# Forward powers only, fewer clears, a split first load, and r scaled ahead of the state's k in a recurrent attention with two MLPs behind it

### What is the reference?

```
state = 0                                   # (4, 8, 48, 48), for 768 steps t:
  y[t]  = r[t] @ (state + (u * k[t]) x v[t])
  state = w * state + k[t] x v[t]
x = y as (3072, 384)
out = sum over 4 experts of p_e * (relu(x @ w1[e]) @ w2[e])      # 384 -> 1024 -> 384
h = out @ w_in;  result = (h * cos(h)) @ w_out                   # 384 -> 2048 -> 384
```

### Which lines change?

Only `pw_up` is built by doubling; its first half (64 powers) is signalled ahead of the last step. ScalarE reads it backwards where `pw_dn` was read, and makes all of `pw_dn` by one reversed copy. Of the buffers for scaled k only the parts that no later scaling writes are cleared; VectorE clears the half of `a_sb[1]` with which TensorE warms up. The first load comes in two parts, k and the r of the heads first. The transposes for `pw_nat` move behind the levels and quad of group 0, and GpSimd waits for them between group 0's r and the loop; in the loop it scales the r of group q+1 and then the `k_st` of group q. The warming products of group 0 are half as wide. In the level products the contraction is over 112 rows instead of 128. The array of r and k lies in memory as 5 x 128 rows of 2 KB instead of 128 rows of 10 KB.

```diff
-        K_T, R_T, K_N = range(3)
-        BLOCKS = slice(3, 5)
+        K_T, R_T, K_N = 0, 3, 4
+        BLOCKS = slice(1, 3)
+        FRONT = slice(0, 3)
+        BACK = slice(3, 5)
...
+        def unused(t, b):
+
+            return t[0:PR, :, :].rearrange("p a c -> p (a c)").rearrange("p (n t i) -> p n t i", t=2, i=b)[:, :, 1, :]
...
-                sp.dma_start(rk[q][:, :, :], rk_groups[4 * c + q, :, :, :]).then_inc(rk_in[q], 16)
+                sp.dma_start(rk[q][:, :, :], rk_groups[4 * c + q, :, :, :].rearrange("z p f -> p z f")
+                             ).then_inc(rk_in[q], 16)
...
-            load_rk(0, 0, free=True)
+            first = rk_groups[0, :, :, :].rearrange("z p f -> p z f")
+            sp.dma_start(rk[0][:, FRONT, :], first[:, FRONT, :]).then_inc(front_in, 16)
+            sp.dma_start(rk[0][:, BACK, :], first[:, BACK, :]).then_inc(rk_in[0], 16)
...
-            for t in k_sc[NL:]:
-                nc.gpsimd.memset(t[:, :, :], 0.0).then_inc(cleared, 1)
+            for lev, b in enumerate(LEVELS):
+                nc.gpsimd.memset(unused(k_sc[NL + lev], b), 0.0).then_inc(cleared, 1)
...
-            def front(c, q):
+            def scale_r(c, q):
                 c, q = c + q // Q, q % Q
-                g = rk[q]
-                pool.wait_ge(rk_in[q], 16 * (c + 1))
+                if isinstance(c, int) and c == 0 and q == 0:
+                    pool.wait_ge(front_in, 16)
+                else:
+                    pool.wait_ge(rk_in[q], 16 * (c + 1))
...
-                if isinstance(c, int) and c == NC - 1:
-                    return
-                if isinstance(c, int) and c == 0 and q == 0:
-                    pool.wait_ge(nat_done, 1)
+            def state_k(c, q):
+                g = rk[q]
+                pool.wait_ge(rk_in[q], 16 * (c + 1))
...
-            front(0, 0)
+            scale_r(0, 0)
+            pool.wait_ge(nat_done, 1)
             with pool.Fori(0, NC - 1) as c:
-                for q in range(1, Q + 1):
-                    front(c, q)
+                for q in range(Q):
+                    scale_r(c, q + 1)
+                    state_k(c, q)
             for q in range(1, Q):
-                front(NC - 1, q)
+                scale_r(NC - 1, q)
...
-            for i in (1, 0):
-                for t in (a_sb[i], a_half[i]):
-                    nc.scalar.activation(t[:, :, :], half_pi[:, 0:1].unsqueeze(2).broadcast_to([128, 2 * B, t.shape[2]]),
-                                         ACT.Copy, scale=0.0).then_inc(cleared_a, 1)
+            for t in (a_sb[1][:, B:2 * B, :], a_half[1][:, :, :], a_sb[0][:, :, :], a_half[0][:, :, :]):
+                nc.scalar.activation(t, half_pi[:, 0:1].unsqueeze(2).broadcast_to([128, t.shape[1], t.shape[2]]),
+                                     ACT.Copy, scale=0.0).then_inc(cleared_a, 1)
             act.wait_ge(tables, 1)
-            nc.scalar.activation(ps_dn, pw_dn[:, :, HC:C], ACT.Copy).then_inc(in_bank, 1)
+            nc.scalar.activation(ps_dn, pw_up[:, :, HC - 1::-1], ACT.Copy).then_inc(in_bank, 1)
             nc.scalar.activation(ps_up, pw_up[:, :, 0:QUAD], ACT.Copy).then_inc(in_bank, 1)
-            nc.scalar.activation(ps_mix[:, :, 0:QUAD - 1], pw_dn[:, :, C - QUAD + 1:C], ACT.Copy).then_inc(in_bank, 1)
+            nc.scalar.activation(ps_mix[:, :, 0:QUAD - 1], pw_up[:, :, QUAD - 2::-1], ACT.Copy).then_inc(in_bank, 1)
             nc.scalar.activation(ps_mix[:, :, QUAD - 1], wu_sb[:, 1, :], ACT.Copy).then_inc(in_bank, 1)
-            act.wait_ge(nat_t, 1)
-            nc.scalar.activation(pw_nat[:, :, 0:PR], ps[:, 7, :].rearrange("p (q c) -> p q c", q=Q)[:, :, 0:PR],
-                                 ACT.Copy).then_inc(nat_done, 1)
+            act.wait_ge(tables, 2)
+            nc.scalar.activation(pw_dn[:, :, :], pw_up[:, :, ::-1], ACT.Copy).then_inc(turned, 1)
             act.wait_ge(cleared_a, 4)
...
             front(0, 0)
+            act.wait_ge(nat_t, 1)
+            nc.scalar.activation(pw_nat[:, :, 0:PR], ps[:, 7, :].rearrange("p (q c) -> p q c", q=Q)[:, :, 0:PR],
+                                 ACT.Copy).then_inc(nat_done, 1)
...
-            for t in k_sc[0:NL]:
-                nc.vector.memset(t[:, :, :], 0.0).then_inc(cleared_dve, 1)
+            nc.vector.memset(a_sb[1][:, 0:B, :], 0.0).then_inc(cleared_dve, 1)
+            for lev, b in enumerate(LEVELS):
+                nc.vector.memset(unused(k_sc[lev], b), 0.0).then_inc(cleared_dve, 1)
 
             step(nc.vector.memset(pw_up[:, :, 0:1], 1.0))
-            step(nc.vector.memset(pw_dn[:, :, C - 1:C], 1.0))
             dve.wait_ge(wu_in, 16)
             step(nc.vector.tensor_copy(w_sq[:, 0, :], wu_sb[:, 0, :]))
             for i in range(7):
                 n = 1 << i
                 by = w_sq[:, i, :].unsqueeze(2).broadcast_to([128, Q, n])
                 nc.vector.tensor_tensor(w_sq[:, i + 1, :], w_sq[:, i, :], w_sq[:, i, :], ALU.mult).then_inc(chain, 1)
-                nc.vector.tensor_tensor(pw_up[:, :, n:2 * n], pw_up[:, :, 0:n], by, ALU.mult).then_inc(chain, 1)
-                count[0] += 2
-                step(nc.vector.tensor_tensor(pw_dn[:, :, C - 2 * n:C - n], pw_dn[:, :, C - n:C], by, ALU.mult))
-            nc.vector.tensor_copy(dp_sum[:, 4, 0:1], w_sq[:, 0, 0:1]).then_inc(tables, 1)
+                count[0] += 1
+                step(nc.vector.tensor_tensor(pw_up[:, :, n:2 * n], pw_up[:, :, 0:n], by, ALU.mult))
+                if 2 * n >= HC:
+
+                    dve.sem_inc(tables, 1)
...
-            def keep_warm(times):
+            def keep_warm(times, n=TB):
 
                 for i in range(times):
-                    nc.tensor.matmul((ps_y, ps_s)[i % 2], a_sb[1][:, 0, :], a_sb[1][:, 0:B, :].rearrange("p a c -> p (a c)"),
-                                     start=True, stop=True)
-
-
-            pe.wait_ge(cleared_a, 1)
-            keep_warm(4)
-            pe.wait_ge(tables, 1)
-            pe.wait_ge(consts_in, 16 * 2)
-
-            for q in range(Q):
-                last = nc.tensor.transpose(ps[:, 7, q * 128:q * 128 + PR], pw_dn[0:PR, q, :], ident_sb[0:PR, :])
-            last.then_inc(nat_t, 1)
+                    nc.tensor.matmul((ps_y, ps_s)[i % 2][:, 0:n], a_sb[1][:, 0, :],
+                                     a_sb[1][:, 0:B, :].rearrange("p a c -> p (a c)")[:, 0:n], start=True, stop=True)
+
+            pe.wait_ge(cleared_dve, 1)
+            keep_warm(3)
             pe.wait_ge(cleared, 2 + NL)
-            pe.wait_ge(cleared_dve, NL)
+            pe.wait_ge(cleared_dve, 1 + NL)
...
-                            last = nc.tensor.matmul(ps[rows, n % RING, at_col:at_col + C], kb[:, a, 0:HC],
-                                                    rb[:, a, :, :].rearrange("p h j -> p (h j)"),
+                            last = nc.tensor.matmul(ps[rows, n % RING, at_col:at_col + C], kb[0:PR, a, 0:HC],
+                                                    rb[0:PR, a, :, :].rearrange("p h j -> p (h j)"),
                                                     start=True, stop=True)
                         last.then_inc(level_done, 1)
                         if warm:
-                            keep_warm(1)
+                            keep_warm(1, TB // 2)
...
             levels(0, 0, warm=True)
-            keep_warm(2)
+            pe.wait_ge(turned, 1)
+            pe.wait_ge(consts_in, 16 * 2)
+
+            for q in range(Q):
+                last = nc.tensor.transpose(ps[:, 7, q * 128:q * 128 + PR], pw_dn[0:PR, q, :], ident_sb[0:PR, :])
+            last.then_inc(nat_t, 1)
...
-    rk_groups = np.stack([by_time(k), by_time(r), by_channel(k)], axis=3)
-    rk_groups = np.concatenate([rk_groups, by_head_and_time(r)], axis=3).reshape(NC * Q, 128, 5, TB)
+    rk_groups = np.stack([by_time(k), by_time(r), by_channel(k)], axis=2)
+    rk_groups = np.concatenate([rk_groups[:, :, 0:1], by_head_and_time(r).transpose(0, 1, 3, 2, 4),
+                                rk_groups[:, :, 1:3]], axis=2).reshape(NC * Q, 5, 128, TB)
```

More of the change, by code:

```diff
@@ L191, in build @@
         dp_in = sem("dp_in")
+        front_in = sem("front_in")
         rk_in = [sem(f"rk_in{i}") for i in range(Q)]
@@ L196, in build @@
         tables = sem("tables")
+        turned = sem("turned")
         cleared = sem("cleared")
@@ L677, in expert_weights, with wait_rk @@
                                         ALU.mult).then_inc(p_done, 1)
-            dve.wait_ge(cleared_dve, NL)
+            dve.wait_ge(cleared_dve, 1 + NL)
             dve.wait_ge(cleared, 2 + NL)
+            def wait_rk(c, q):
+                if isinstance(c, int) and c == 0 and q == 0:
+                    dve.wait_ge(front_in, 16)
+                else:
+                    dve.wait_ge(rk_in[q], 16 * (c + 1))
             def scale_k(c, q, levels):
                 c, q = c + q // Q, q % Q
-                dve.wait_ge(rk_in[q], 16 * (c + 1))
+                wait_rk(c, q)
                 for lev in levels:
@@ L984, in levels @@
```

(4 more changed lines are left out.)

### What did one profiled run look like?

How to read it: one execution, slowest core, us unless ns; L and a number is a source line. 1 busy time by engine, 2 the same in 40 slices (tenths; PEclk the granted TensorE clock), 3 DMA queues, 4 the chain that set the end, 5 groups by cost and what they waited for, 6 DMA issues and landing times.

```text
span 1374.9 us, 25694 instructions
## 1 busy us (share of the span) xinstructions
PE 1353.7 (98%) x9558; PEld 1132.6 (82%) x9558; DVE 763.0 (55%) x1115; ACT 566.3 (41%) x1043; POOL 408.2 (30%) x303
## 2 busy tenths in 40 slices
PE   8799989999999999999999999999999999999998
PEld 6799978888888888888888888888888888888886
DVE  7899955533333344333333344344677677776766
ACT  4566653211211112111121111122577777777775
POOL 8799961101101101101001011011264344344333
PEclk9999999999999999999999999999999999999999
DMA  7667730111101101101101101101000000000011
GB/s 278 218 224 258 254 102 8 44 40 39 38 16 39 38 15 38 43 18 38 38 15 38 38 15 38 40 24 55 3 23 23 0 23 23 0 23 0 23 46 69
DMA packets 24119, 79.37 MB, mean 58 GB/s; under 512 B 3984, under 2 KB 4112, under 8 KB 21008
## 3 DMA queue, kind: packets, MB, share of 16 engines
q1 hardware_dynamic: 23936, 78.88, 17.1%
q10 hardware_dynamic: 144, 0.00, 0.0%
HBM read 69.38 MB, written 4.77 MB: 54 GB/s over the span
## 4 chain that ended last, share of the span: by engine, by line
PE 94%; DVE 3%; issue 2%; ACT 1%; DVEq 0%; POOLq 0%; POOL 0%; ACTq 0%
PE ps L1037 43%; PE ps L1047 42%; PE ps L946 3%; PE ps L985 2%; PE ps L1014 1%; PE ps L1006 1%; DVE k_mix L716 1%; PE ps L919 1%; DVE k_sc L690 1%; PE ps L974 1%; PE ps L1027 0%; ACT a_half L516 0%; DVE r_late L706 0%; DVE acc L908 0%; DVE a_half L745 0%
## 5 line engine op out<-in xcount | busy, mean ns | idle before, releaser
L1047 PE MATMUL ps<-h_hi,w_split 128*128 128x512 f32 x1728 | 579.1, 389 | 1.7 <-POOL h_lo L443 1.7
L1037 PE MATMUL ps<-x_hi,w_split 128*128 (+1 forms) x1728 | 578.7, 389 | 1.9 <-DVE h_lo L787 1.9
L787 DVE SCALAR_TENSOR_TENSOR h_lo<-ps,h_hi 128x512 fp32r<-128x512 f32 x192 | 132.8, 692 | 470.3 <-ACT h_hi L579 470.3
L1047 PEld LDWEIGHTS ps<-h_hi,w_split 128*128 128x128 f32 x1728 | 324.3, 188 | 70.4 <-POOL h_lo L443 3.0
L1037 PEld LDWEIGHTS ps<-x_hi,w_split 128*128 128x128 f32 x1728 | 324.3, 188 | 69.7 <-DVE h_lo L787 2.2
L579 ACT ACTIVATE h_hi<-ps 128x512 fp32r<-128x512 f32 x192 | 114.9, 598 | 619.9 <-PE ps L1037 619.9
L1047 PE MATMUL ps<-h_lo,w_split 128*128 128x512 f32 x864 | 336.2, 389 | 0.0
L1037 PE MATMUL ps<-x_lo,w_split 128*128 (+1 forms) x864 | 336.1, 389 | 0.0
L407 POOL TENSOR_TENSOR w_split<-w_raw,w_split 128x512 f32 (+1 forms) x72 | 106.5, 1481 | 689.7 <-ACT w_split L534 689.6
L443 POOL TENSOR_TENSOR h_lo<-h_ang,h_hi 128x512 fp32r<-128x512 f32 x96 | 124.9, 1301 | 251.8 <-ACT h_hi L603 251.8
L1037 PEld LDWEIGHTS ps<-x_lo,w_split 128*128 128x128 f32 x864 | 162.2, 188 | 33.6
(11 more groups left out here) (75 smaller groups left out, 961.3 us busy)
## 6 DMA issues: line engine op xcount, KB each, us to landing
rk<-rk_groups SPq DMA_DIRECT2D x24, 1280.0 KB, 5.6
p_bc<-p_rows SPq DMA_DIRECT2D x48, 256.0 KB, 3.2
w_raw<-w_up SPq DMA_DIRECT2D x12, 768.0 KB, 4.9
w_raw<-w_dn SPq DMA_DIRECT2D x12, 768.0 KB, 5.6
vv<-v_groups SPq DMA_DIRECT2D x24, 256.0 KB, 3.0
out<-acc SPq DMA_DIRECT2D x5, 768.0 KB, 3.8
x_lo<-y_sb SPq DMA_DIRECT2D x36, 96.0 KB, 2.5
x_lo<-y_sb SPq DMA_DIRECT2D x12, 64.0 KB, 2.3
```

Of the source, the lines that this page charges most:

```text
L787: nc.vector.scalar_tensor_tensor(h_lo[k % HB][:, :], ps[:, k % 2, :], 0.0, h_hi[k % HB][:, :].bitcast(F32), ALU.max, ALU.subtract).then_in ...
L1037: last = nc.tensor.matmul(ps[:, k % 2, :], up(parity, w, i, k % FT), x[:, i, ds(col, TB)], start=i == 0 and n == 0, stop=i == KT - 1 and n ...
L1047: last = nc.tensor.matmul(ps_acc[half][:, m, :], down(parity, w, ft, m), h[k % HB][:, :], start=ft == 0 and n == 0, stop=ft == FT - 1 and ...
```

### What were the times without the change?

| | |
|---|---|
| median of the runs | 1376.53 us |
| profiled execution, its own time | 1376.45 us |
| its span | 1374.9 us |
| granted TensorE clock, mean | 0.999 |
| busy: TensorE, VectorE, ScalarE, GpSimd | 98%, 55%, 41%, 30% |
| chain that ended last: TensorE, VectorE, issue | 94%, 3%, 2% |

### Did it help?

About level: a run takes 0.46% more time than it did.

The changed kernel took 1383.39 us (median of 20 runs, 1376.42 to 1396.63), the kernel before 1376.61 us (20 runs, 1371.64 to 1378.51). The ratio is 1.0046, 95% interval 1.0029 to 1.0064: 6.8 us slower. The profiled execution took 1383.62 us, with a span of 1381.8 us and a mean granted clock of 0.988 (before 0.999). Over the 20 runs of the changed kernel that mean lies between 0.983 and 0.996.

The account below looks back on a forecast made before the run. TensorE was taken to set the time, busy 26.92 of 27.00 us in the settled attention. The 2.2 us won at the beginning would be spent waiting, so no change: 1376.3 us, range 1373.3 to 1378.6.

Parts of the forecast that it names:

- the powers come earlier: Beginning: first signal no longer waits for seventh step; mirrored products and clears give 1.2 us; GpSimd starts group 0 at 7.0, not 9.25.
- GpSimd then stands still until the natural-order powers are copied: Before group 1's r: the copy comes behind all of group 0, to 16.8 us, 1.1 us later than the former 15.72.
- four scalings of r take 4.98 us: Group 1: scalings end at 21.8 us, two levels follow, the quad starts at about 23.1, against 23.21 before.
- the later groups have almost the old place: Groups behind group 1: the 2.2 us are spent waiting, so their starts hardly move.
- arrives at the end undiminished: Whole kernel: TensorE works without gaps behind the beginning, so any gain there reaches the end in full.
- GpSimd has room in the settled attention: Settled attention: GpSimd's busy 26.49 us in 27.00 leave little, but enough, for state k behind r.
- The strongest way to the other side: First block: 2 KB rows and shorter idle queue remove waits for instructions; 4 us less, to 1372.5 us; chance of faster 0.18.

### Why was the prediction wrong?

The main cause of the loss is one wait. In the changed kernel GpSimd waits, between the r of group 0 and the r of group 1, for the powers in natural order, and the transposes that make them come behind all of group 0 on TensorE. With this one wait moved to the first `k_st`, the first operation that needs the powers, and all else left as changed, the kernel took 1374.09 us against 1383.39 with the wait and 1376.25 without the change: the wait costs 9.3 us, and the rest of the change gains 2.2. With the warming products of the kernel before put back, the same move was worth 5.7 us (1383.49 against 1377.78).

- That the powers come earlier, and GpSimd starts at about 7.0 us instead of 9.25: right, and it started sooner still, at 6.26 us. The seventh step and its signal were 1.0 us of this, as forecast; the rest, estimated at 1.2 us, came to 2.0.
- That GpSimd then stands still until the natural-order powers are copied, and starts on group 1 at 16.8 us, later than before: right. It stood still for 5.74 us and started at 17.21.
- That four scalings of r take 4.98 us and group 1's quad starts at 23.1: mis-sized. They took 6.04 us, since one of the four took 2.36 us and the others about 1.27, and the quad started at 25.07.
- That the 2.2 us won are merely spent waiting and "the later groups have almost the old place": the step that failed. The sum counted the wait as lateness and left out what it does to TensorE, which had no product for 2.28 us and few for 5 us behind that. Its granted clock fell from 1.00 to 0.50, 1.2 GHz, from about 18 to 32 us. At half clock group 1's quad took 3.57 us instead of 2.16, the first product of its values 1.95 instead of 1.08 and the second 1.86 instead of 1.08. So group 2 started at 32.50 us instead of 27.42: 2.0 of these 5.08 us were there when group 1's quad started (25.07 against 23.06), and the other 3.1 came at half clock behind that. The Trainium skill says in "TensorE: Matmul & The Clock Gate", Part 1, that the clock of the array rests at half rate and that activity releases it. The trace agrees on the two levels, 0.50 and 1.00. It also shows that one idle stretch does not settle it: the kernel before had one of 2.35 us at 43 to 45 us and kept 1.00 behind it.
- That what the beginning gives "arrives at the end undiminished": wrong. Group 4 started at 45.85 us against 45.57, so nearly all of the 5.08 us was made up by there, and group 7 was 5.45 us late again.
- That GpSimd has room in the settled attention for the new state's k behind r: right. From group 7 to group 22 the changed kernel took 101.50 us, the one before 101.71.
- The strongest way to the other side, that 2 KB rows and a shorter idle queue spare the waits for instructions and give 1372.5 us: not seen with the change as it stands. With rows of 10 KB put back the kernel took 1381.59 us, within the spread of the changed one.
- The range, 1373.3 to 1378.6 us, was drawn as if the runs lay as close as those before (1371.64 to 1378.51). They ranged from 1376.42 to 1396.63, at a mean clock of 0.983 to 0.996; the seven shortest had 0.993 or more and the one at 0.983 took 1387.72. But the clock does not order all of them: 1387.68 us came with 0.993 and the longest with 0.986.

Two rivals were ruled out as the main cause: the 2 KB rows by the run just named, the fewer and narrower warming products by the run with those of before put back, 1383.49 us. As a lesser cause the warming products are not ruled out. With the wait moved alone the profiled execution had a clock of 0.61 from 9 to 12 us, behind 1.73 us without a product, and with the wider products back as well it kept 1.00 for 33 us; the medians go the other way (1374.09 and 1377.78 us). The late transposes put alone into the kernel before made it 2.4 us slower (1378.63 us), with the same wait (5.83 us) and half clock.

What stays open is how the 9.3 us part into clock and lateness, by what way the early loss lasts, and why the same wait costs only 2.4 us in the kernel before.

- Keeping TensorE busy through the wait held the clock at 1.00 and brought group 2 to 28.63 us. The kernel then took 1380.86 us, 2.5 us less than with the change, which is within the spread of the runs; and there one product of VectorE lasted 6.22 us beside GpSimd, which ran late without a pause.
- Between the profiled executions with the wait and with the wait moved (the longest of its 11 runs, 1378.23 us) there are 3.0 us at group 2, 2.6 at group 4, 5.6 at group 5 and 5.4 at the end. The second part comes with a wait in front of group 5 that I take to be for instructions, 1.95 us against 0.44, and half clock behind it. Why it is longer is not shown. Half clock before group 7 and 1.6 us lost at the change to the MLPs are in both, so they arise without the wait too.
- In its first pass through the groups the kernel before loses 4.9 us in three waits that I take to be for instructions. With the late transposes alone 1.1 us of them are left, so a later start seems to cover them; this is argued, not shown.

### What carries over to other kernels?

Put a wait ahead of the first operation that needs what it waits for, not at the nearest convenient place: a one-off wait ahead of a loop holds up all that the loop begins with. When a change makes TensorE idle at the beginning, count not only the idle time but the products behind it at half clock, and look at the spread of the runs and not at one profile. A gain or a loss in the first microseconds need not arrive as it is: here 5.08 us at group 2 were 0.28 at group 4 and 5.45 at group 7. So compare the starts of the stages all the way to the settled part.

### What did the runs show of the hardware?

VectorE's product of r with the powers, both operands in SBUF, took a median of 0.71 us (0.67 to 1.41) between 77 and 175 us of the kernel before and 1.22 (0.69 to 1.47) of the changed one. In both it lies within GpSimd's scalings of r, so the overlap alone does not make the difference. From 94 to 121 us it starts 0.9 to 1.4 us behind the first of the four scalings in the kernel before and 1.6 to 1.9 us behind it in the changed one; whether that decides stays open. Once, in the kernel that kept TensorE busy through the wait, it took 6.22 us, to 0.5 us behind a stretch in which GpSimd ran through five operations without a pause. The Trainium skill, "SBUF — State Buffer", section "SBUF: two separate sides", says that GpSimd and a VectorE operation with two SBUF inputs share a port pair under an exclusive lock for a whole instruction. The long durations agree with a wait of VectorE for GpSimd, though no run here shows the lock itself, and the longest was more than one instruction's length: 6.22 us against 1.25 for one scaling. In the settled attention the longer product cost nothing: from group 7 to group 22 the changed kernel took 101.50 us, the one before 101.71.
